# Expert tiles of a routed feed-forward stage written out in place of a hardware loop

### Which function is being tuned?

```python
def _moe2_ref(x, w_gate, w_output_gate, w1, w2):      # x 1536x512, w1 8x512x1024, w2 8x1024x512
    logits = x @ w_gate
    e_idx = np.argmax(logits, axis=1)
    probs = softmax(logits)                            # with 1e-9 in the denominator
    gate_w = probs[np.arange(N), e_idx]
    eom = 1.0 / (1.0 + np.exp(-(x @ w_output_gate)))
    for e in range(E):
        mask = e_idx == e
        h = np.maximum(x[mask] @ w1[e], 0.0)
        ye = h @ w2[e]
        out[mask] = gate_w[mask, None] * eom[mask, e, None] * ye
```

### What does the change do?

The body of each engine's loop becomes a function of a Python integer. On TensorE, VectorE and GpSimd it is called for i = 1 to 10 without condition, on ScalarE for i = 0 to 10; the rest, i = 11 to 17, stand in conditions nested in each other, so that the first one that fails skips all that follow. Waits and slices that used the loop's register now have constants. The table reads remain, at constant addresses.

```diff
--- before.py
+++ after.py
@@ -351,6 +351,13 @@
             return eng.value_load(tab[0:1, at:at + 1] if isinstance(at, int) else tab[0:1, bass.ds(at, 1)],
                                   min_val=least, max_val=top)
 
+        def if_more_tiles(eng, tiles, body, i):
+
+            with eng.If(tiles > i + 1):
+                body(i)
+                if i + 2 < MAXT:
+                    if_more_tiles(eng, tiles, body, i + 1)
+
         block = ctx.enter_context(nc.Block())
 
         @block.sync
@@ -622,9 +629,9 @@
                 pool.wait_ge(xe_ready, i + 1)
                 gather(i + 1)
             step_on(0)
-            with pool.Fori(1, MAXT - 1) as i:
-                with pool.If(tiles > i + 1):
-                    step_on(i)
+            for i in range(1, NU - 1):
+                step_on(i)
+            if_more_tiles(pool, tiles, step_on, NU - 1)
             scatter(last_tile)
             pool.wait_ge(out_stored, 16 * tiles)
             pool.sem_inc(all_scattered, 1)
@@ -980,9 +987,9 @@
                 dve.sem_inc(passed_dve, 1)
 
             tile(0)
-            with dve.Fori(1, MAXT - 1) as i:
-                with dve.If(tiles > i + 1):
-                    tile(i)
+            for i in range(1, NU - 1):
+                tile(i)
+            if_more_tiles(dve, tiles, tile, NU - 1)
             weigh(last_tile)
 
         @block.scalar
@@ -1150,21 +1157,24 @@
             with act.If(starts > 0):
                 weights_hi(w1_parts, 1, 1)
                 weights_hi(w2_parts, 1, 1)
-            with act.Fori(0, MAXT - 1) as i:
-                with act.If(tiles > i + 1):
-                    starts = entry(act, T_STARTS + 2 + i, 1)
-                    slot, k = entry(act, T_SLOT + 2 + i, 1), entry(act, T_ORD + 2 + i, E - 1)
-                    with act.If(starts > 0):
-
-                        act.wait_ge(he_ready[1], i + 1)
-                        weights_hi(w1_parts, slot, k)
-                    relu_half(i + 1)
-                    rows_hi(i + 2)
-                    hidden_hi(i + 1)
-                    with act.If(starts > 0):
-                        act.wait_ge(ye_ready, i + 1)
-                        weights_hi(w2_parts, slot, k)
-                    act.sem_inc(passed_act, 1)
+            def tile(i):
+                starts = entry(act, T_STARTS + 2 + i, 1)
+                slot, k = entry(act, T_SLOT + 2 + i, 1), entry(act, T_ORD + 2 + i, E - 1)
+                with act.If(starts > 0):
+
+                    act.wait_ge(he_ready[1], i + 1)
+                    weights_hi(w1_parts, slot, k)
+                relu_half(i + 1)
+                rows_hi(i + 2)
+                hidden_hi(i + 1)
+                with act.If(starts > 0):
+                    act.wait_ge(ye_ready, i + 1)
+                    weights_hi(w2_parts, slot, k)
+                act.sem_inc(passed_act, 1)
+
+            for i in range(0, NU - 1):
+                tile(i)
+            if_more_tiles(act, tiles, tile, NU - 1)
 
         @block.tensor
         def _(pe):
@@ -1472,12 +1482,15 @@
             rows_transpose(2)
             down(0, 0, 0)
             hidden_transpose(1)
-            with pe.Fori(1, MAXT - 1) as i:
-                with pe.If(tiles > i + 1):
-                    up(i + 1, *of_tile(i + 1))
-                    rows_transpose(i + 2)
-                    down(i, *of_tile(i))
-                    hidden_transpose(i + 1)
+            def tile(i):
+                up(i + 1, *of_tile(i + 1))
+                rows_transpose(i + 2)
+                down(i, *of_tile(i))
+                hidden_transpose(i + 1)
+
+            for i in range(1, NU - 1):
+                tile(i)
+            if_more_tiles(pe, tiles, tile, NU - 1)
             down(last_tile, *of_tile(last_tile))
 
 
```

### What did one profiled run look like?

The page is one execution under the profiler, slowest core; times in us unless marked ns, Lnnn a source line. Parts: engine busy times, 40 slices in busy tenths (PEclk is TensorE's granted clock), DMA queues, the critical chain, the costliest instruction groups (busy, mean ns, idle before and its releaser), DMA issues.

```text
span 783.0 us, 12104 instructions
## 1 busy us (share of the span) xinstructions
PE 724.7 (93%) x3868; PEld 620.4 (79%) x3869; DVE 451.8 (58%) x947; ACT 333.7 (43%) x631; POOL 138.2 (18%) x174
## 2 busy tenths in 40 slices
PE   1799999999999999999999999999739989999994
PEld 0699999899999878888888888888637768888883
DVE  4799999899999844545343444333564672222221
ACT  0687877787788823333122222222123551111210
POOL 5333443344333100000000000000011221211111
PEclk9999999999999999999999999999859999999997
DMA  4644554464544220000200010000146530111110
GB/s 112 157 124 125 151 152 130 117 169 124 151 107 118 88 75 1 0 1 17 92 1 0 1 54 0 1 1 1 54 175 243 200 136 27 40 40 52 42 40 26
DMA packets 37772, 61.58 MB, mean 79 GB/s; under 512 B 5983, under 2 KB 18015, under 8 KB 37728
## 3 DMA queue, kind: packets, MB, share of 16 engines
q1 hardware_dynamic: 35120, 53.43, 23.3%
q0 software_dynamic: 2400, 7.34, 2.6%
q10 hardware_dynamic: 208, 0.24, 0.1%
HBM read 37.79 MB, written 9.96 MB: 61 GB/s over the span
## 4 chain that ended last, share of the span: by engine, by line
PE 83%; DVE 6%; DMA 4%; SPq 2%; issue 2%; ACT 1%; ACTq 0%; POOL 0%; DVEq 0%; POOLq 0%
PE ps L1175 52%; PE ps L1220 7%; PE ps L1235 7%; PE ps L1207 4%; PE ps L1208 4%; PE ps L1249 2%; DMA kq_lo<-kq_hi 2%; PE ps L1190 1%; PE ps L1442 1%; PE ps L1356 1%; DVE neg_max L684 1%; DVE pt_lo L699 1%; PE ps L1418 1%; SPq L391 1%; DMA q_split<-kq_lo 1%
## 5 line engine op out<-in xcount | busy, mean ns | idle before, releaser
L1175 PE MATMUL ps<-x_parts,w_in_hi 128*128 128x512 f32 x384 | 118.3, 389 | 0.0
L761 DVE TENSOR_TENSOR g_sb<-g_sb 128x512 f32<-128x512 f32 x48 | 33.2, 692 | 142.2 <-ACT g_sb L1058 142.2
L1002 ACT ACTIVATE probs<-ps,row_bias,row_scale 128x768 f32<-128x768 f32 x96 | 95.4, 993 | 21.7 <-DVE row_bias L690 21.6
L684 DVE TENSOR_REDUCE neg_max<-ps 128x1 f32<-128x768 f32 x96 | 91.4, 953 | 16.3 <-PE ps L1208 15.9
L699 DVE TENSOR_TENSOR pt_lo<-ps,pt_hi 128x384 fp32r<-128x384 f32 x192 | 97.2, 548 | 0.8 <-ACT pt_hi L1014 0.8
L1014 ACT ACTIVATE pt_hi<-ps 128x384 fp32r<-128x384 f32 x192 | 84.4, 491 | 30.8 <-PE ps L1220 29.3
L1058 ACT ACTIVATE g_sb<-ps 128x512 f32<-128x512 f32 x48 | 28.7, 598 | 151.3 <-PE ps L1175 151.3
L1220 PE MATMUL ps<-ident,probs 128*128 128x128 f32 x576 | 83.1, 279 | 2.4 <-DVE pt_lo L699 2.4
L1175 PEld LDWEIGHTS ps<-x_parts,w_in_hi 128*128 128x128 f32 x384 | 72.0, 188 | 14.9
L1220 PEld LDWEIGHTS ps<-ident,probs 128*128 128x128 f32 x576 | 64.5, 141 | 20.5 <-issue 14.7
L1175 PE MATMUL ps<-w_sb,xe_hi 128*128 (+1 forms) x224 | 74.4, 414 | 5.4 <-DVE xe_lo L934 2.8
(11 more groups left out here) (173 smaller groups left out, 1214.3 us busy)
## 6 DMA issues: line engine op xcount, KB each, us to landing
w_raw<-in_moe_w SPq DMA_DIRECT2D x12, 1024.0 KB, 7.6
w_in_raw<-in_moe_w_in SPq DMA_DIRECT2D x16, 256.0 KB, 3.0
w_out_raw<-in_moe_w_out SPq DMA_DIRECT2D x16, 256.0 KB, 3.2
kq_raw<-in_q SPq DMA_DIRECT2D x16, 192.0 KB, 3.8
v_nat<-in_v SPq DMA_DIRECT2D x16, 192.0 KB, 3.2
q_split<-kq_hi SPq DMA_DIRECT2D x16, 192.0 KB, 2.8
q_bits<-kq_hi SPq DMA_DIRECT2D x16, 192.0 KB, 3.1
q_split<-kq_lo SPq DMA_DIRECT2D x16, 192.0 KB, 3.5
```

What stands on the lines that cost most here:

```text
L684: nc.vector.tensor_reduce(neg_max[:, m], banks(2 * (g % 2), 2), AX.XY, ALU.max, negate=True).then_inc(stats_step, 1)
L761: nc.vector.tensor_tensor(g_sb[:, m, :], g_sb[:, m, :], g_sb[:, m, :], ALU.mult).then_inc(g_step, 1)
L1002: nc.scalar.activation(probs[:, m, :].rearrange("p (c n) -> p c n", c=2), banks(2 * m, 2), ACT.Exp, bias=row_bias[:, m:m + 1], scale=row_s ...
L1175: ins = nc.tensor.matmul(out, stationary[a], moving[b], start=first and (a, b) == passes[0], stop=last and (a, b) == passes[-1])
```

### How long did it take before?

| what | value |
|---|---|
| median of 3 runs | 787.02 us (786.26 to 787.89) |
| the profiled execution | 784.76 us, its span 783.0 us |
| mean granted clock of TensorE | 0.977 |
| PE busy | 724.7 us (93%) |
| DVE busy | 451.8 us (58%) |
| ACT busy | 333.7 us (43%) |
| POOL busy | 138.2 us (18%) |
| instructions | 12104 |

### What was expected?

Bound by TensorE where the change acts; before tile 4, 1.1 us of issue, 1.3 us of clock and 0.2 us of VectorE's pause, end 0: 787.0 - 2.6 = 784.4 us, 8 times in 10 between 781.0 and 787.8.

### What happened to the run time?

Change in run time: -0.47%.

| | before | changed |
|---|---|---|
| median of 7 runs | 786.86 us | 782.47 us |
| range | 786.26 to 787.89 | 781.32 to 784.73 |
| profiled span | 783.0 us | 781.1 us |
| instructions executed | 12104 | 11590 |

The ratio is 0.9953, with a 95% interval of 0.9940 to 0.9966: the changed kernel is 2.7 to 4.7 us faster; 0.9953 itself is 3.7 us. The profiled execution of the kernel before took 784.76 us, less than all seven runs in the table, so the two spans differ by less than the medians.

A forecast was written before the change was run, and what follows sets the result against it.

The forecast's parts named there:

- The steady tiles win nothing: In most of the fourteen tiles, TensorE's back-to-back matmuls (`up` block 5.61 us) already hide branches and table reads; no gain.
- Half of TensorE's 2.15 us goes, 1.1 us: Before tile 4, TensorE's issue of 2.15 us after four transposes loses about half, 1.1 us; two table reads stay.
- Most of the clock loss of 1.8 us goes, 1.3 us: Block after that gap takes 7.42 us at lowered clock instead of 5.61; the shorter gap wins back 1.3 us.
- VectorE's pause shrinks by 0.2 us: VectorE's 0.71 us between its two weight passes shrinks by some 0.2 us, bringing `h_nat` forward before tile 4.
- The end comes out even, 0 us: After the last full tile, one far jump replaces five empty rounds: 0 us, from 2 us won to 2 us lost.
- The rival, 3 to 4 us lost to the jump and to longer code: Jump and longer code cost 3 to 4 us more, gap before tile 4 stays: 790 us; slower at all 0.16.

### Why was the prediction right, and where its terms were off?

The prediction said 784.4 us, 2.6 us won, all of it before tile 4, and nothing at the end. Measured were 782.47 us against 786.86 (ratio 0.9953, 0.9940 to 0.9966). It had the right place and the right mechanism. Its sum came out low: one term was 0.2 us too high, the three others 0.25, 0.3 and 0.6 us too low.

**The main cause** is one place: TensorE's pause before the `up` block of tile 4, where its queue had run dry. It shrank from 2.15 to 1.26 us, and it came 0.8 us earlier because a pause of VectorE ahead of it was gone. The shorter pause kept the granted clock up, so that the block behind it took 5.87 us instead of 7.42. By the traces that is 3.2 us. With only the bodies up to i = 3 written out and the loop kept for all others, the kernel took 782.73 us, the whole gain.

**"The steady tiles win nothing": right.** There TensorE has queued matmuls while its sequencer goes round. In the kernel before its loop instructions for tile 13 ran at 748.7 us, 3.3 us ahead of the `up` block they led to. The block took 5.61 us in loop and straight code alike.

**"Half of TensorE's 2.15 us goes, 1.1 us": right, slightly too much.** With TensorE's tiles alone written out, tile 4 started 0.87 us earlier. Ahead of the table reads the loop had put a branch back (227 ns), a condition (83 ns) and register operations. The reads, 0.3 us each and more with the work around them, stayed.

**"Most of the clock loss of 1.8 us goes, 1.3 us": right in kind, 1.55 us in size.** The 1.8 us was the whole distance from 7.42 us to a steady block's 5.61, and only 1.55 us of it was clock: behind the shorter pause the block took 5.87 us at a granted clock of 1.00, and the other 0.26 us stayed. Two table reads more in the changed kernel lengthened the pause to 2.56 us, and the block behind it went back to 7.41 us though no matmul was added; the kernel took 785.03 us.

**"VectorE's pause shrinks by 0.2 us": mis-sized.** This is the term that failed. The whole 0.71 us between its two weight passes vanished, and with VectorE's tiles alone written out tile 4 started 0.80 us earlier (784.86 us in all). The prediction gave no working for its 0.2 us. A pause is not the sequencer's work but what is left of it after the overlap. The sequencer starts on the next tile while the engine is still at the last piece. In the kernel before it needed from 626.1 us, where it is done with that piece, to 629.54; the engine was free at 628.83. Of its rows for the loop, the condition and the table reads, 626 to 640 us:

```profile
L983 DVEq ALU_OP  x2: 40/40/40, 626.2 to 639.9; - x2
L983 DVEq COMPARE_BRANCH  x1: 62/62/62, 626.3 to 626.3; - x1
L983 DVEq FUSED_REGOPS  x1: 51/51/51, 626.6 to 626.6; - x1
L984 DVEq COMPARE_BRANCH  x1: 49/49/49, 626.8 to 626.8; - x1
...
L351 DVEq TENSOR_LOAD <-tab x3: 301/308/318, 627.0 to 628.5; - x3
```

In the changed kernel the same work ran from 627.7 to about 630.1 us, 2.4 instead of 3.4 us, and the engine was busy until 630.38:

```profile
L351 DVEq TENSOR_LOAD <-tab x3: 300/303/313, 627.8 to 629.1; - x3
```

So 1.0 us less of sequencer work took away the whole of a 0.71 us pause, although the three table reads stayed.

**"The end comes out even, 0 us": right within 0.3 us.** The prediction read the 2.09 us of issue before the last `down` as five empty rounds and two table reads. The rounds were over when that issue began at 765.43 us; what they did was to hold back the reads, which ran from 765.3 to 766.6 us. In the kernel before, TensorE's sequencer went five times round an empty loop. It began at 761.1 us and left the loop at 765.1, each round with two taken branches of some 215 ns:

```profile
L1475 PEldq COMPARE_BRANCH  x2: 217/218/218, 762.0 to 762.8; - x2
...
L1476 PEldq COMPARE_BRANCH  x1: 214/214/214, 762.4 to 762.4; - x1
```

In the changed kernel one taken jump over the remaining tiles took 3.63 us. 4.0 us of rounds against 3.6 us of jump accounts for the 0.3 us of the trace; in three other kernels that have the jump it took 3.97 to 4.13 us, so the gain at the end is not a dependable one. What either form costs was seen in a kernel for exactly 14 tiles, without the conditional ones: 779.99 us. Its last block began 1.3 us sooner than in the changed kernel and ran 1.56 us shorter at full clock.

That the jump waits for code was not shown by a run of its own, but it fits with the DMA queues: from 755 us to the end the kernel before had no instruction packets, the changed one these:

```profile
q8 instruction: 3, 0.05, 0.9%
q14 instruction: 5, 0.04, 0.6%
```

With TensorE alone written out, whose jump took 3.99 us, the three packets of q8 were there too; the kernel for exactly 14 tiles, which has no such jump, had one.

The Trainium skill, "Runtime: NRT & Kernel Launch", section "Instruction fetch mechanics", says that a taken branch whose target isn't in the engine's two pages of code forces a DMA fetch of the target page before execution goes on. The trace agrees with that rule as far as it goes: the far jump took 3.63 us, the loop's way back some 0.22 us.

**The rival, 3 to 4 us lost to the jump and to longer code, did not come.** The jump costs that much, but the empty rounds had cost the same. The pause before tile 4, which by this rival the table reads would have kept, went from 2.15 to 1.26 us. The longer straight code showed no pause of its own: from the first transposes of the stage to the `up` block of tile 1 the two kernels took 13.6 and 13.5 us. And with every body from i = 1 on inside conditions (783.55 us, ratio 0.9964, 0.9949 to 0.9980) or with the loop from i = 4 on, tile 4 started within 0.1 us of the changed kernel's.

One part stays open: the medians differ by 4.4 us, the expert stage of the two traces by 3.55. The ratio's own value is 3.7 us and its interval, 2.7 to 4.7 us, holds both; nothing outside the stage was changed, so the rest is put down to the spread of the runs.

### What carries over to other kernels?

In this kernel loop control, conditions and table reads cost time only where an engine's queue was dry. Look for "issue" behind a late input, not at the number of rounds, and write out only the tiles around it (the bodies up to i = 3 gave the whole gain here). There a small saving can come back more than doubled on TensorE, because the pause also decides on the clock of the block behind it: 0.87 us less of pause gave 2.4 us. A run-time number of tiles is paid for at the end in either form, empty rounds or one far jump (about 3 us with the clock here).

### What did the runs show of the hardware beyond that?

- The sum of TensorE's idle time before a block did not tell the clock behind it; its longest unbroken stretch sorts the cases here. With TensorE alone written out it idled 1.0 us and, after four transposes, 1.27 us more, and the block of 24 matmuls ran at full clock (5.86 us). With VectorE alone written out it idled 1.88 us in one piece and the block took 7.42 us. Before `up` of tile 1 it idled 1.1 us in the kernel before (5.87 us). Before the last `down` it idled 1.48 us in the kernel for exactly 14 tiles (5.87 us) and 2.70 us in the changed kernel (7.43 us). What the chip goes by is not shown by these runs.
- A table read into a register took 0.30 us on TensorE and VectorE alike (294 to 318 ns), and each delays what follows by some 0.65 us, with the register operations and gaps around it (two more reads lengthened the pause by 1.30 us).
- A compare-and-branch on TensorE's sequencer took 68 to 98 ns where it fell through, 214 to 237 ns where it was taken nearby, and 3.6 to 4.1 us where it jumped over the remaining tiles.
